# Weighted values on four array tiles, a later wait for phi, expert loads from unit 4 on

### Which function is being tuned?

```python
for t in range(S):
    cur = einsum('bhd,bhe->bhde', u[None] * kt, vt)
    y[:, :, t] = einsum('bhd,bhde->bhe', rt, state + cur)
    state = wt[:, :, :, None] * state + einsum('bhd,bhe->bhde', kt, vt)
x = y.transpose(0, 2, 1, 3).reshape(3072, 384)

logits = x @ phi                       # 3072 x 32 slots
d = softmax(logits, over tokens);  c = softmax(logits, over slots)
slot_out[e] = relu((d.T @ x)[e] @ w1[e]) @ w2[e]
x = c @ slot_out

out = (x @ w_a) * (x @ w_b) @ w_out
```

### What was edited?

The odd head's results of `attend` and `carried_in` go to the partitions of the other chunk (`half(c ^ h)`), so `keep_x` puts them back in three instructions. `keys_back` moves behind the decay and bonus matmuls. The wait for `phi` moves from ahead of the loop into `logits`. There are 5 warm-up matmuls in place of 11. The 20 pieces of the early experts' weights are issued in units 4 to 23 and no longer in 0 to 19.

```diff
--- before.py
+++ after.py
@@ -76,7 +76,7 @@
         EZ = 4
         QB = 3
         CB = 4
-        WARM = 11
+        WARM = 5
         RW = 32
         RKB = 4
         VB = 4
@@ -321,6 +321,7 @@
 
         scores2 = sc2[:, :, 0:HP * TC].rearrange("p h (a t) -> p h a t", t=TC)
         kv2 = sc2[:, :, HP * TC:HP * TC + HP * D].rearrange("p c (a d) -> p c a d", d=D)
+
         y2 = xp2[:, :, 0:HP * D].rearrange("p h (a d) -> p h a d", d=D)
 
         def by_chunk(tile):
@@ -419,8 +420,10 @@
                     load_rk_of(n + 5)
                 if n + VB - 1 < NT:
                     load_v_of(n + VB - 1)
-                if n < 5 * EZ:
-                    load_piece(n // 5, n % 5)
+                if n >= NT - 5 * EZ:
+
+                    i = n - (NT - 5 * EZ)
+                    load_piece(i // 5, i % 5)
 
             def load_w1(e):
                 sp.dma_start(w1_of(expert_slot(e)), w1_dram(e)).then_inc(load_late[e - EZ], 16)
@@ -772,8 +775,11 @@
                 if n >= 2:
                     dve.wait_ge(pe_xT, n - 1)
                     dve.wait_ge(x_kept, n - 1)
-                ve.tensor_tensor(x_new[n % 2].rearrange("p (a h d) -> p h a d", h=2, d=D), y2,
-                                 z[:, n % 2].rearrange("p (a h) d -> p h a d", h=2), ALU.add).then_inc(x_done, 1)
+                dst = x_new[n % 2].rearrange("p (a h d) -> p h a d", h=2, d=D)
+                bonus = z[:, n % 2].rearrange("p (a h) d -> p h a d", h=2)
+                ve.tensor_tensor(dst[:, 0], y2[:, 0], bonus[:, 0], ALU.add)
+                ve.tensor_tensor(dst[half(0), 1], y2[half(1), 1], bonus[half(0), 1], ALU.add)
+                ve.tensor_tensor(dst[half(1), 1], y2[half(0), 1], bonus[half(1), 1], ALU.add).then_inc(x_done, 1)
 
             def causal(n):
                 dve.wait_ge(pe_att, n)
@@ -1051,7 +1057,7 @@
                 pe.wait_ge(x_done, now)
                 for a in range(HP):
                     for c, h in corners:
-                        last = mm(y2[half(c), h, a], att[half(c), h, a], v_in[half(c), b % VB, 2 * a + h], start=a == 0)
+                        last = mm(y2[half(c ^ h), h, a], att[half(c), h, a], v_in[half(c), b % VB, 2 * a + h], start=a == 0)
                 last.then_inc(pe_att, 1)
 
             def carried_in(q, b):
@@ -1064,7 +1070,7 @@
                 states = (s_even[:, b], s_odd[:, b % 2])
                 for a in range(HP):
                     for h, c in corners:
-                        last = mm(y2[half(c), h, a], rr[half(h), b % 2, a, half(c)], states[c][half(h), a], start=False)
+                        last = mm(y2[half(c ^ h), h, a], rr[half(h), b % 2, a, half(c)], states[c][half(h), a], start=False)
                 last.then_inc(pe_x, 1)
 
             def x_back(q, b):
@@ -1078,6 +1084,7 @@
                 last.then_inc(pe_xT, 1)
 
             def logits(q):
+                pe.wait_ge(load_phi, 16)
                 pe.wait_ge(xT_done, (q + 1) * B + AHEAD)
                 for kt in range(KT):
                     for b in range(B):
@@ -1097,7 +1104,6 @@
             decay_sums(0, 1)
             bonus_sums(0, 1, bonT_ps)
             bonus_back(0, 0)
-            pe.wait_ge(load_phi, 16)
             pe.wait_ge(dve_const, N_DVE_CONST)
             with pe.Fori(0, NQ) as q:
                 for b in range(B):
@@ -1107,22 +1113,22 @@
                         with pe.If(q > 0):
                             logits(q - 1)
                     if b + 2 < B:
-                        keys_back(q, b + 1)
                         decay_sums(q, b + 2)
                         bonus_sums(q, b + 2, bonT_ps)
                         bonus_back(q, b + 1)
+                        keys_back(q, b + 1)
                     elif b + 1 < B:
-                        keys_back(q, b + 1)
                         with pe.If(q < NQ - 1):
                             decay_sums(q + 1, b + 2 - B)
                             bonus_sums(q + 1, b + 2 - B, bonT_ps)
                         bonus_back(q, b + 1)
+                        keys_back(q, b + 1)
                     else:
                         with pe.If(q < NQ - 1):
-                            keys_back(q + 1, 0)
                             decay_sums(q + 1, b + 2 - B)
                             bonus_sums(q + 1, b + 2 - B, bonT_ps)
                             bonus_back(q + 1, 0)
+                            keys_back(q + 1, 0)
                     attend(q, b)
                     if b == 0:
                         with pe.If(q > 0):
```

### What does the profiler show before the change?

How to read it: one execution, slowest core, us unless ns; L and a number is a source line. 1 busy time by engine, 2 the same in 40 slices (tenths; PEclk the granted TensorE clock), 3 DMA queues, 4 the chain that set the end, 5 groups by cost and what they waited for, 6 DMA issues and landing times.

```text
span 302.2 us, 12827 instructions
## 1 busy us (share of the span) xinstructions
PE 277.0 (92%) x5390; PEld 213.3 (71%) x5390; DVE 145.1 (48%) x301; ACT 133.6 (44%) x330; POOL 127.9 (42%) x144
## 2 busy tenths in 40 slices
PE   8597799999999999998588999986999989999995
PEld 7476678878887888787434655443555569999995
DVE  1153164655656573746473322339764295454420
ACT  3444366665756667663241222221000274545532
POOL 4844445756556576632158977307543000000000
PEclk9688799999999999999999999997999999999999
DMA  7828179887987997836960999970000002222222
GB/s 242 329 73 283 36 273 296 301 298 267 315 301 271 307 325 267 303 129 219 372 242 12 326 380 404 404 254 0 0 2 0 0 19 87 80 102 83 78 104 78
DMA packets 28489, 59.42 MB, mean 197 GB/s; under 512 B 2480, under 2 KB 21552, under 8 KB 28464
## 3 DMA queue, kind: packets, MB, share of 16 engines
q1 hardware_dynamic: 28464, 59.11, 55.6%
HBM read 54.38 MB, written 4.72 MB: 196 GB/s over the span
## 4 chain that ended last, share of the span: by engine, by line
PE 84%; DVE 5%; DMA 3%; issue 3%; ACT 2%; POOL 1%; SPq 0%; DVEq 0%; POOLq 0%
PE bank L967 19%; PE cum L967 18%; PE xp L967 18%; PE sc L967 14%; PE bank L1042 5%; PE bank L1077 4%; PE bank L1165 2%; DMA phi_sb<-in_moe_phi_dram 2%; PE cum L1009 2%; DMA w_in<-in_w_dram 1%; PE xp L1165 1%; POOL cc L531 1%; PE sc L1206 1%; POOL q L547 1%; DVE qq L911 1%
## 5 line engine op out<-in xcount | busy, mean ns | idle before, releaser
L491 POOL TENSOR_TENSOR kk<-rk_in,e_neg 128x512 f32<-128x512 f32 x24 | 28.4, 1182 | 50.4 <-ACT e_neg L566 50.4
L767 DVE TENSOR_TENSOR rr<-rk_in,cum 128x512 f32<-128x512 f32 x24 | 16.5, 688 | 63.2 <-PE xp L967 54.0
L497 POOL TENSOR_TENSOR rkT<-rk_in 128x512 f32<-128x512 f32 x24 | 30.7, 1280 | 7.9 <-DMA rk_in<-in_rk_dram 7.9
L967 PE MATMUL bank<-g_hi,c_hi 128*128 128x384 f32 x96 | 32.1, 335 | 0.8 <-DVE g_lo L927 0.8
L531 POOL TENSOR_TENSOR cc<-c_row 128x512 f32<-128x512 f32 x24 | 27.5, 1147 | 11.0 <-ACT c_row L645 5.4
L967 PE MATMUL bank<-g_hi,c_lo 128*128 128x384 f32 x96 | 32.1, 334 | 0.0
L967 PE MATMUL bank<-g_lo,c_hi 128*128 128x384 f32 x96 | 32.1, 334 | 0.0
L967 PE MATMUL xp<-v_in,att 64*64 64x48 f32 x768 | 27.5, 221 | 1.3 <-DVE att L782 1.0
L967 PEld LDWEIGHTS xp<-v_in,att 64*64 64x64 f32 x768 | 24.5, 135 | 4.3 <-issue 1.6
L721 ACT ACTIVATE o_sb<-bank,row_scale 128x384 f32<-128x384 f32 x24 | 14.0, 583 | 27.5 <-PE bank L967 27.5
L547 POOL TENSOR_TENSOR q<-bT,aT 128x512 f32<-128x512 f32 x12 | 16.0, 1337 | 22.7 <-DVE bT L894 11.5
(11 more groups left out here) (171 smaller groups left out, 588.9 us busy)
## 6 DMA issues: line engine op xcount, KB each, us to landing
rk_in<-in_rk_dram SPq DMA_DIRECT2D x24, 512.0 KB, 3.9
w_early<-in_moe_w_dram SPq DMA_DIRECT2D x12, 512.0 KB, 5.9
w_early<-in_moe_w_dram SPq DMA_DIRECT2D x8, 768.0 KB, 6.9
w_late<-in_moe_w_dram SPq DMA_DIRECT2D x4, 1536.0 KB, 8.5
w_early<-in_moe_w_dram SPq DMA_DIRECT2D x4, 1536.0 KB, 10.3
w_in<-in_w_dram SPq DMA_DIRECT2D x24, 192.0 KB, 2.9
v_in<-in_v_dram SPq DMA_DIRECT2D x24, 192.0 KB, 5.1
out_dram<-o_sb SPq DMA_DIRECT2D x24, 192.0 KB, 1.9
```

The costliest lines, as they stand in the source:

```text
L491: g.tensor_tensor(by_chunk(kk[:, n % 2]), by_chunk(rk_in[:, n % RKB, 1]), dec, ALU.mult).then_inc(kk_done, 1)
L497: g.tensor_tensor(rkT[:, n % 2], rk_in[:, n % RKB, 0], rk_in[:, n % RKB, 1], ALU.mult).then_inc(rk_done, 1)
L767: ve.tensor_tensor(by_chunk(rr[:, n % 2]), by_chunk(rk_in[:, n % RKB, 0]), e_pos[:, :, :, 0:TC], ALU.mult).then_inc(rr_done, 1)
L967: return t_.matmul(o, lhsT, rhs, start=start, stop=stop, skip_group_check=True)
```

### What were the times without the change?

| what | value |
|---|---|
| median of 3 runs | 303.36 us (302.38 to 303.56) |
| the profiled execution's own time; its span | 303.95 us; 302.2 us |
| TensorE busy over the span | 277.0 us (92%) |
| chain that ended last, by engine | PE 84%, DVE 5%, DMA 3%, issue 3%, ACT 2%, POOL 1% |
| 50 to 100 us: PE, ACT, POOL, DVE busy | 49.52, 32.98, 30.37, 27.92 us of 50 |
| 10 to 15, 15 to 20, 20 to 25 us: granted clock | 0.54, 0.78, 1.00 |
| scores of three successive units begin (the second unit has the logits matmuls) | 84.15, 89.10, 94.81 us |
| `keep_x` on VectorE, 128x384, one instruction | 0.55 us |
| VectorE instruction of 128x192 on PSUM (`s_odd`) | 0.36 us |
| 11 warm-up matmuls begin, take | 1.07 us, 5.06 us |
| ScalarE's first log decays | 3.38 us, 0.52 us |
| pieces of early experts: 12 x 512 KB, 8 x 768 KB (the first after 21.20 us) | 5.9 and 6.9 us from issue to landing |

### Faster or slower?

The edit saved 3.5% of the run time.

The changed kernel took 293.56 us (median of 4 runs, 292.16 to 296.59), the kernel before 303.46 us beside it (302.38 to 305.19). The ratio is 0.9653, with a 95% interval of 0.9576 to 0.9730: faster by 3.5%, about 10 us. The changed kernel's profiled execution took 292.57 us, with a span of 290.9 us against 302.2.

A forecast was written before the change was run, and what follows sets the result against it. TensorE was taken to set the attention's pace, with the decay buffer's loop limiting plain units after the change. From 303.4 us, 6 for the 24 units and 2.5 for the start came off: about 295 us, predicted 295.0, range 290.5 to 300.0.

The forecast's parts named there:

- The decay buffer as the new limit: Attention: moved key transposes make the single decay buffer's loop about 4.75 us; a plain unit gains 0.2 us, not 0.44.
- two handovers of 0.1: Decay buffer loop: two handovers of 0.1 us each, counted in its round of about 4.75 us.
- The gain of four units: Attention: four units gain about 1.1 us, the one with the logits the full 0.44; all 24 about 6 us.
- Takes back part of that: Attention: moving the key transposes takes back part of the about 0.44 us that TensorE's own work falls by per unit.
- The start: Kernel start: scores waited 1.75 us for phi, warm-up held decay sums until 6.06 us; gain counted as 2.5 us.
- w of the third unit: Kernel start: most of the second gain, the start's, ends at the load of w for unit 2.
- The clock: Kernel start: the clock, which fell to 0.54 there, may take some of the 2.5 us gain.
- Fits into VectorE's idle time: Attention unit: extra VectorE instructions, 3 x 0.36 us for 0.55 us, fit into its idle 1.94 us.
- The expert loads: Later expert loads still land long before use; less early traffic may shorten the first units a little; no size given.
- The case in which the kernel would end slower: Decay buffer loop of 5.1 us, not 4.75: 18 x 0.15 us more, about 306 us; slower by over 0.5% 0.06.

### Why was the prediction right, and where its terms were off?

The prediction was 295.0 us, with a range of 290.5 to 300.0, and the kernel took 293.56 us.

**The main cause of the gain is the placement of the weighted values on four quarters of the array.** In the trace, 32 matmul records of a unit take 0.68 us where they took 1.14, and TensorE set the pace of these units. The Trainium skill says under "TensorEngine Tiling (Array Packing)", Key Properties, that different tiles can load weights and multiply in parallel; 1.14 against 0.68 us agrees. The steady part of the attention can be measured by `e_neg`, which ScalarE computes once in each unit: from the seventh unit's to the last one's are 17 intervals. They took 89.30 us before and 82.28 after the change. With the placement alone added to the kernel before they took 81.75 us, and the whole kernel 299.88 us against 305.06 beside it (ratio 0.9799). With everything of the change but the placement they took 88.88 us, and the kernel 300.77 us (ratio 0.9822). So the 7 us of the steady units are the placement's. In whole times the other parts alone brought nearly as much, 4 to 5 us against 5 to 6, and that part is less well understood (see the start, below).

**The decay buffer as the new limit: right.** It was said that the moved key transposes and the copy behind them would make the round over the single decay buffer 4.75 us long, and that a plain unit would gain 0.2 us and not the 0.44 that TensorE saves. The round is 4.71 us, against 4.92 for a plain unit before, TensorE waits 0.33 us for rr in it, and rr waits for ScalarE. With the transposes ahead of the decay sums again, plain units took 4.46 us and the wait was gone. The closeness of 4.75 is partly luck. Its terms (2.5 to e_neg, 1.42, 0.69, and two handovers of 0.1) add up to 4.81; e_neg began 2.28 us after the decay sums and not 2.5, and the handovers took 0.13 and 0.21 us (80.54 to 80.67 and 67.16 to 67.37).

**The gain of four units: mis-sized, 1.1 us forecast, 1.6 measured.** Two of each four units did better than said. The one with the logits matmuls went from 5.72 to 5.10 us (0.62, forecast 0.44). The one in which TensorE's hardware loop turns went from 5.35 to 4.78 us (0.57); the forecast counted it as a plain one. Where TensorE sets the pace, its pause at the turn of the loop (5.35 - 4.92 = 0.43 us) and its logits matmuls count in full. In the changed kernel it has spare time in the plain units, and pause and logits fall partly into it. The run with the transposes first shows the other side: 4.46 us in plain units, but mostly up to 4.91 and 5.26 in these two, 19.1 us for four against 19.3. For this reason moving the transposes took back almost nothing in the steady units: 81.93 and 82.28 us for 17. "Takes back part of that" was right for a plain unit and nearly empty for four of them. For the whole kernel it is open: with the transposes first it took 297.11 us at a ratio of 0.9663, the changed kernel 293.56 at 0.9653.

**The start: 2.5 us forecast, 2.3 measured, but not by the path that was forecast.** The forecast was that the first scores would no longer wait for phi and the first decay sums no longer for the warm-up, and that 2.5 us of this would stay. With 11 warm-up matmuls and the early wait for phi put back into the changed kernel, it took 296.51 us and the changed kernel beside it 294.17; the ranges of the two overlap, so the size is known to 2 us or so. Their first scores are 1.9 us apart (13.02 and 11.09 us), but at the sixth unit that was gone (34.75 and 35.24 us), and the 2.9 us at the seventh come from a later pause of 1.68 us without a known reason and a granted clock of 0.50 behind it. That the sum of 2.3 us agrees with 2.5 may be luck; whether the early wait leads to that pause is open. Of the two parts, the warm-up brought at most 0.2 us at the first e_neg (6.21 us with 11, 6.19 and 6.01 with 5). As forecast, w of the third unit was the next limit: its log decay began at 10.47 us (before: 10.84), and the second e_neg at 11.43 (11.58).

**The clock may hold a part of the gain in the first units.** The forecast named it as something that might take away. Between 10 and 40 us the granted clock of the kernel before was below 1.00 in five of six stretches of 5 us (0.54 to 0.84), and 1.00 in all six of the changed kernel. The changed kernel gained 4.8 us in its first seven units. The placement alone gained nothing there, at clocks as low as before (0.57 to 0.84 in the same five stretches), and everything but the placement gained 1.8 us. No run tells the clock's part from the work's. The steady 7 us don't depend on it: the clock was at 1.00 there in both.

**A term that was missing: the end of the attention.** `keep_x` takes 1.09 us in three instructions where it took 0.55. "Fits into VectorE's idle time" held while decays were being worked on. In the last units nothing else fills TensorE's time, and it waits for `keep_x` and for the masked scores behind it. TensorE's timeline of the kernel before, and then of the changed one:

```profile
138.72 1.13 PE L967 MATMUL xp<-v_in,att 64*64 64x48 f32 x32 [0.35 <-issue]
...
142.84 1.13 PE L967 MATMUL xp<-v_in,att 64*64 64x48 f32 x32 [0.96 <-DVE att L782]
...
145.74 0.55 PE L1077 MATMUL bank<-ident,x_odd 128*128 128x128 f32 x3 [0.68 <-DVE x_odd L775]
```

```profile
126.88 0.80 PE L973 MATMUL xp<-v_in,att 64*64 64x48 f32 x32 [0.93 <-DVE att L788]
...
130.75 0.68 PE L973 MATMUL xp<-v_in,att 64*64 64x48 f32 x32 [1.05 <-DVE att L788]
...
133.74 0.55 PE L1083 MATMUL bank<-ident,x_odd 128*128 128x128 f32 x3 [1.22 <-DVE x_odd L782]
```

The wait for the last x grew by 0.54 us, which is what `keep_x` grew by; the wait for the masked scores was there before, once, and is now there twice. From the logits matmuls ahead of the last decay sums to the last ones are 14.63 us (120.33 to 134.96), and were 14.39 (132.48 to 146.87), though three attends in between save 0.46 us each: 1.6 us of delay. With everything of the change but the placement they are 14.33 us. The Trainium skill says under "TensorEngine Tiling (Array Packing)", Performance Considerations, that tiling makes TensorE faster but not the reading of PSUM, which may become the limit after a fourfold speedup. Here one group of matmuls became 1.7 times as fast; that this stretch did not get shorter agrees with the first half, and the split of `keep_x` adds to it.

**The expert loads** were forecast to matter little. With them back in units 0 to 19 the pace was the same (82.30 us for 17 units) and the kernel took 296.81 us at a ratio of 0.9722, whose interval overlaps the changed kernel's; not shown either way below 3 us.

The range held the sum, and the total is closer than its terms. By the forecast's own rates the 17 steady units gain 17/4 x 1.1 = 4.7 us and measured 7.0; the first seven 1.9 + 2.5 = 4.4 and measured 4.8, of which the cause is in part open; the end of the attention was put at nothing and lost 1.6 us of what its units save. The case in which the kernel would end slower, at 306 us, left out the 2.5 us of the start; with them it would have been about 304.

### What carries over to other kernels?

When small matmuls run over 32 records in one group, compare the time of such groups with each other: one that takes 1.6 times as long for fewer columns (1.14 against 0.70 us here) may be using fewer parts of the array, and changing only where its results lie can mend it. Count what the mended placement costs the engine that reads PSUM, and look for it where that engine has no slack, at the end of a stage first. And before adding up savings per iteration, write down each loop over a single buffer beside the busiest engine's own sum: an engine with a little spare time hides pauses that counted in full while it was the limit.

### What did the runs show that was not expected?

- TensorE pauses for which the profile names no wait ("issue"), of 0.7 to 2.8 us, come in the first 45 us, in the first passes through the loop body, in every kernel run: 1.74 and 1.77 us before, 0.73 and 1.87 in the changed kernel. From one kernel to the next they often stand at other instructions. After a pause of 1.88 us at 33 us the granted clock fell to 0.50 (35 to 40 us) in the kernel without the placement, and after one of 1.87 us at 34 us to 0.56 in the one with the key transposes first; after one of 1.87 us at almost the same time it stayed at 1.00 in the changed kernel, and in the one with the expert loads from unit 0. What decides that is open, and with it part of the spread of 2 to 6 us between runs of one kernel.
- The granted clock and the durations do not always agree at the start: in the changed kernel the clock stands at 1.00 from 10 to 15 us, yet 32 score records took 1.13 us there, as they did before at a granted 0.54, and 0.69 us from 18.5 us on. There the duration is the better witness.
- An instruction of VectorE on 64 partitions and 192 elements took 0.36 us, as long as one on 128 partitions: splitting it by partitions saved nothing here.
